# The first half sequence's attention by pairs of heads, with part of its work on GpSimd

### Which function is being tuned?

```python
# q, k, v: 4 x 8 heads x 768 x 64; mem_k, mem_v: 8 per head
scores = scale * np.matmul(q_c, k_full.transpose(0, 1, 3, 2))
scores = scores - np.max(scores, axis=-1, keepdims=True)
a = np.exp(scores)
a = a / (np.sum(a, axis=-1, keepdims=True) + 1e-09)
out[:, :, c_start:c_end] = np.matmul(a, v_full)
...
h = x @ w_in                                      # 512 -> 2048
g = np.maximum(h, 0.0) + alpha * np.minimum(h, 0.0)
x = g @ w_out                                     # 2048 -> 512
...
h = x @ w_in                                      # second layer, 512 -> 2048
g = h * (1.0 / (1.0 + np.exp(-1.702 * h)))
x = g @ w_out
```

### Which lines change?

The first half sequence's attention is done by pairs of heads and chunks of 32 queries, as that of all later tiles is. Its two row operations that take a whole pair's scores are shared out: the subtraction of the row maximum is on GpSimd for all four pairs, the scaling by the inverse sum on GpSimd for pairs 0 and 1. The loads of queries and keys and those of values are separate for these four pairs. The first tile's up products use other PSUM banks, so that blocks 4 and 5 wait for no earlier block to be read. In the first tile the next half sequence's pairs are scored after steps 5, 11, 17 and 23 (before: 0, 6, 12 and 18), and the filler matmuls are placed anew. Weight blocks are split at other points. The windows' mask, their buffers and their input tensor are gone.

```diff
-EARLY = 5
-EARLY_AT = [1, 2, 3, 4, HEADS - 1, HEADS + 1, HEADS + 1, HEADS + 1]
+FIRST_SCORES_AT = [5, 11, 17, 23]
+EARLY_HIGH, EARLY_LOW = 6, 5
 EARLY_LOADS = 9
...
+LOWERED_BY_POOL = (0, 1, 2, 3)
+SCALED_BY_POOL = (0, 1)
...
-    return 2 * i - 12 if i >= len(EARLY_AT) else {5: 0, 6: 2, 7: 3}[i]
+    return {5: 0, 6: 2, 7: 4}.get(i, 2 * i - 8)
...
-        windows = "p (w k) -> p w k"
-        pt_pair = pt[:, :, :].rearrange("p e n -> p (e n)")[:, 0:TURNED]
         pair_bank = [p_score, p_turn]
-        score_bank, turn_bank = [p_score, p_y[0]], [p_turn, p_y[1]]
-        first_bank = [p_h[0], p_h[1], p_y[2], p_y[3]]
-
-        first_loaded, x_part_done = [sem(f"first_loaded{h}") for h in range(HEADS)], sem("x_part_done")
+        early_bank = [p_y[0:2], p_h]
+        first_bank = [p_y[2], p_y[3], p_score, p_turn]
+
+        values_loaded = [sem(f"values_loaded{p}") for p in range(PAIRS)]
...
+            def load_early(n):
+                sp.dma_start(pair_raw[:, n, 0:PV], pair_qkv[n, :, 0:PV]).then_inc(pair_loaded[n], DMA)
+
+            def load_early_values(n):
+                sp.dma_start(pair_raw[:, n, PV:PAIR], pair_qkv[n, :, PV:PAIR]).then_inc(values_loaded[n], DMA)
+
...
-            load_first(0)
-            load_first(1)
-            load_first(2)
+            load_early(0)
+            load_early(1)
+            load_early_values(0)
             load_weights(0)
-            load_first(3)
+            load_early_values(1)
+            load_early(2)
             load_weights(1)
-            load_first(4)
+            load_early(3)
             load_weights(2)
-            load_first(5)
+            load_early_values(2)
             load_weights(3)
-            load_first(6)
-            load_first(7)
+            load_early_values(3)
             sp.dma_start(alpha_sb[:, :], alpha).then_inc(alpha_loaded, DMA)
             load_weights(4)
-            load_pair_in(0, 0, wait=False)
             load_weights(5)
             load_weights(6)
-            load_pair_in(1, 1, wait=False)
+            load_pair_in(PAIRS, 0)
             load_weights(7)
+            load_pair_in(PAIRS + 1, 1)
             load_weights(8)
-            tile(0, weights=True)
+            tile(0, first=True)
...
-            for h in range(CLEARED):
-                pool.memset(raw_first[h][D:P, 0:VO], 0.0).then_inc(rows_cleared, 1)
...
+            def lower(n):
+                if n in LOWERED_BY_POOL:
+                    pool.wait_ge(shifted, n + 1)
+                    pool.tensor_tensor(by_row(n), by_row(n), each_row(pair_shift, n), ALU.add).then_inc(lowered, 1)
+
+            def scale(n):
+                if n in SCALED_BY_POOL:
+                    pool.wait_ge(inverted, n + 1)
+                    pool.tensor_tensor(by_row(n), by_row(n), each_row(pair_inv, n), ALU.mult).then_inc(probs_ready, 1)
+
+            lower(0)
+            lower(1)
+            scale(0)
+            scale(1)
+            split_weights(0)
+            lower(2)
+            split_weights(1)
+            lower(3)
+            scale(2)
+            split_weights(2)
+            scale(3)
+            split_weights(3)
+            split_weights(4)
...
+            def copy_turned(n, p, early=False):
+                act.wait_ge(turned, n + 1)
+                if not (early and n < 2):
+                    act.wait_ge(head_ready, n - 1)
+                low, high = early_bank[p % 2] if early else pair_bank
+                act.activation(turned_of(p)[:, 0:2 * P], low[:, 0:2 * P], ACT.Copy).then_inc(pt_done, 1)
+                act.activation(turned_of(p)[:, 2 * P:TURNED], high[:, 0:P], ACT.Copy).then_inc(pt_done, 1)
+
+            def take_early(n):
+                act.wait_ge(head_ready, n + 1)
+                for e in range(2):
+                    for b in range(2):
+                        last = act.activation(by_chunk(x_hi, n, e, b), by_head(early_bank[n % 2], e, b), ACT.Copy)
+                    last.then_inc(x_half_done, 1)
...
+            exponentials(0, 0)
+            exponentials(1, 1)
+            split_weights(0)
+            copy_turned(0, 0, early=True)
+            take_early(0)
+            copy_turned(1, 1, early=True)
+            take_early(1)
+            split_weights(1)
+            exponentials(2, 2)
+            split_weights(2)
+            exponentials(3, 3)
+            split_weights(3)
+            copy_turned(2, 2, early=True)
+            take_early(2)
+            copy_turned(3, 3, early=True)
+            take_early(3)
+            split_weights(4)
+            split_weights(5)
...
+            def mask_scores(n, p, part, early=False):
+                dve.wait_ge(score_ready, n + 1)
+                if not (early and n < 2):
+                    dve.wait_ge(turned, n - 1)
                 for e in range(2):
...
-                dve.wait_ge(shifted, HEADS + n + 1)
+                if early and n in LOWERED_BY_POOL:
+                    return
+                dve.wait_ge(shifted, n + 1)
                 dve.tensor_tensor(by_row(p), by_row(p), each_row(pair_shift, p), ALU.add).then_inc(lowered, 1)
...
+                dve.wait_ge(sum_guarded, n + 1)
                 dve.reciprocal(pair_inv[:, p % 2, :], pair_total[:, p % 2, :]).then_inc(inverted, 1)
-                dve.wait_ge(inverted, HEADS + n + 1)
+                if early and n in SCALED_BY_POOL:
...
+            def split_early(n):
+                for e in range(2):
+                    dve.wait_ge(x_half_done, 2 * n + e + 1)
+                    for b in range(2):
+                        last = dve.tensor_tensor(by_chunk(x_lo, n, e, b), by_head(early_bank[n % 2], e, b),
+                                                 by_chunk(x_hi, n, e, b), ALU.subtract)
+                last.then_inc(x_part_done, 1)
...
+            mask_scores(0, 0, 0, early=True)
+            mask_scores(1, 1, 0, early=True)
+            normalise(0, 0, early=True)
+            normalise(1, 1, early=True)
+            split_early(0)
+            mask_scores(2, 2, 0, early=True)
+            split_early(1)
+            mask_scores(3, 3, 0, early=True)
+            normalise(2, 2, early=True)
+            normalise(3, 3, early=True)
+            split_early(2)
+            split_early(3)
...
+            def score(n, p, early=False):
+
+                pe.wait_ge(pair_loaded[p], DMA * (n // PAIRS + 1))
+                if early and n:
+                    pe.wait_ge(masked, 2 * n)
+                elif n == PAIRS:
+                    pe.wait_ge(g_done, H_FREE + AHEAD)
+                elif not early:
+                    pe.wait_ge(head_taken, n)
                 for g in range(QUADS):
...
+            def turn(n, p, early=False):
+
+                pe.wait_ge(probs_ready, n + 1)
+                if early and n >= 2:
+                    pe.wait_ge(x_part_done, n - 1)
+                low, high = early_bank[n % 2] if early else pair_bank
                 for g in range(QUADS):
...
-                if first and AHEAD <= f < AHEAD + 2:
-                    pe.wait_ge(g_done, H_FREE + f - AHEAD + 1)
-                elif not (first and f < AHEAD):
+                if first and f in (2, 3):
+                    pe.wait_ge(masked, 2 * PAIRS)
+                elif not (first and f < AHEAD + 2):
...
-            for h in range(HEADS + 3):
-                if h < HEADS:
-                    keep_clock(BEFORE_SCORE.get(h, 0))
-                    score_first(h)
-                if h == 2:
-                    pe.wait_ge(ident_ready, 1)
-                if 2 <= h < HEADS + 2:
-                    keep_clock(BEFORE_TURN.get(h - 2, 0))
-                    turn_first(h - 2)
-                if h >= 5:
-                    half, chunk = BESIDE[h - 5]
-                    up(0, 2 * half, True, [chunk])
-                    up(0, 2 * half + 1, True, [chunk])
-                if 2 <= h < HEADS + 2:
-                    keep_clock(BEFORE_VALUES[h - 2] if h - 2 < len(BEFORE_VALUES) else 0)
-                    values_first(h - 2)
+            keep_clock(12)
+            score(0, 0, early=True)
+            keep_clock(5)
+            score(1, 1, early=True)
+            pe.wait_ge(ident_ready, 1)
+            keep_clock(14)
+            turn(0, 0, early=True)
+            keep_clock(3)
+            values(0, 0, early=True)
+            keep_clock(3)
+            score(2, 2, early=True)
+            turn(1, 1, early=True)
+            keep_clock(3)
+            values(1, 1, early=True)
+            keep_clock(4)
+            up(0, 0, True, [0])
+            score(3, 3, early=True)
+            up(0, 0, True, [1])
+            keep_clock(12)
+            up(0, 1, True, [0])
+            up(0, 1, True, [1])
+            turn(2, 2, early=True)
+            up(0, 2, True, [0])
+            values(2, 2, early=True)
+            up(0, 2, True, [1])
+            turn(3, 3, early=True)
+            up(0, 0, True, [2])
+            values(3, 3, early=True)
+            up(0, 1, True, [2])
+            up(0, 2, True, [2])
```

(144 more changed lines are left out.)

155 lines of the change are left out of this document (26 added, 129 removed).

### What does the profiler show before the change?

One profiled execution on the slowest core, in us unless ns is written; L12 is line 12 of the kernel. 1 busy time (PEld: TensorE's weight loads), 2 busy tenths in 40 slices (PEclk: granted clock), 3 DMA queues, 4 the chain that ended last, 5 costly groups with the idle time before them and its releaser, 6 DMA issues.

```text
span 1097.3 us, 20617 instructions
## 1 busy us (share of the span) xinstructions
PE 1082.6 (99%) x8043; PEld 978.0 (89%) x8043; DVE 704.4 (64%) x1022; ACT 416.6 (38%) x734; POOL 413.8 (38%) x323
## 2 busy tenths in 40 slices
PE   8899999999999999999999999999999999999997
PEld 7799999999999999999999988888888888888886
DVE  7665554555545646535635344778987698797778
ACT  7543333333333333333333145335345244344330
POOL 5561232333343333313326222454333273334234
PEclk9899999999999999999999999999999999999999
DMA  9540533544535435413333076666777666677545
GB/s 268 180 182 1 182 127 122 193 155 167 186 104 193 153 116 212 135 60 129 121 129 137 1 259 192 192 194 191 261 220 255 196 190 198 194 240 220 167 143 171
DMA packets 80853, 184.75 MB, mean 168 GB/s; under 512 B 5504, under 2 KB 10624, under 8 KB 80768
## 3 DMA queue, kind: packets, MB, share of 16 engines
q1 hardware_dynamic: 63616, 145.78, 41.1%
q10 hardware_dynamic: 17152, 37.75, 9.4%
HBM read 141.57 MB, written 41.94 MB: 167 GB/s over the span
## 4 chain that ended last, share of the span: by engine, by line
PE 94%; DVE 3%; issue 1%; ACT 1%; POOL 0%; POOLq 0%; DVEq 0%; ACTq 0%
PE p_h L1212 8%; PE p_y L1230 8%; PE p_y L1232 8%; PE p_y L1231 8%; PE p_h L1214 8%; PE p_h L1213 8%; PE p_y L1240 6%; PE p_y L1241 6%; PE p_y L1242 6%; PE p_h L1241 3%; PE p_h L1240 3%; PE p_h L1242 3%; PE p_score L1191 2%; PE p_score L1241 2%; PE p_turn L1241 2%; PE p_turn L1240 2%
## 5 line engine op out<-in xcount | busy, mean ns | idle before, releaser
L537 POOL TENSOR_TENSOR gs_lo<-hidden,gs_hi 128x1024 fp32r<-128x1024 f32 x60 | 154.5, 2578 | 273.8 <-ACT gs_hi L744 273.8
L465 POOL TENSOR_TENSOR g_lo<-g_raw,g_hi 128x384 fp32r<-128x384 f32 x112 | 121.0, 1080 | 312.9 <-ACT g_hi L627 312.8
L893 DVE TENSOR_SCALAR g_raw<-p_h,alpha_sb 128x384 f32<-128x384 f32 x126 | 77.5, 615 | 222.5 <-PE p_h L1214 218.9
L1230 PE MATMUL p_y<-g_hi,w_hi 128*128 128x384 f32 x512 | 176.1, 344 | 0.1
L1212 PE MATMUL p_h<-x_hi,w_hi 128*128 128x384 f32 x504 | 173.3, 344 | 0.0
L1232 PE MATMUL p_y<-g_hi,w_lo 128*128 128x384 f32 x512 | 171.5, 335 | 0.0
L1231 PE MATMUL p_y<-g_lo,w_hi 128*128 128x384 f32 x512 | 171.1, 334 | 0.0
L1214 PE MATMUL p_h<-x_hi,w_lo 128*128 128x384 f32 x504 | 169.3, 336 | 0.0
L1213 PE MATMUL p_h<-x_lo,w_hi 128*128 128x384 f32 x504 | 169.2, 336 | 0.0
L627 ACT ACTIVATE g_hi<-g_raw 128x384 fp32r<-128x384 f32 x128 | 67.2, 525 | 258.3 <-DVE g_raw L895 258.3
L1240 PE MATMUL p_y<-gs_hi,down_ring 128*128 128x512 f32 x336 | 130.9, 390 | 0.9 <-DVE rest L1009 0.9
(11 more groups left out here) (147 smaller groups left out, 2016.6 us busy)
## 6 DMA issues: line engine op xcount, KB each, us to landing
up_ring<-pairs SPq DMA_DIRECT2D x84, 512.0 KB, 4.3
down_ring<-pairs SPq DMA_DIRECT2D x84, 512.0 KB, 4.3
pair_raw<-pair_qkv SPq DMA_DIRECT2D x28, 960.0 KB, 6.3
pairs<-pair_split ACTq DMA_DIRECT2D x16, 1024.0 KB, 5.0
pairs<-pair_split ACTq DMA_DIRECT2D x16, 768.0 KB, 3.6
w_ring<-weights SPq DMA_DIRECT2D x16, 512.0 KB, 5.3
w_raw<-halves ACTq DMA_DIRECT2D x16, 512.0 KB, 7.2
x<-y_out SPq DMA_DIRECT2D x32, 192.0 KB, 3.0
```

Source lines behind the costliest of these rows:

```text
L465: pool.tensor_tensor(g_lo[:, f % GRING, :], g_raw[:, f % 2, :], g_hi[:, f % GRING, :], ALU.subtract).then_inc(g_lo_done, 1)
L537: pool.tensor_tensor(gs_lo[:, j], source, gs_hi[:, j], ALU.subtract).then_inc(gs_lo_pool, 1)
L893: dve.tensor_scalar(g, h, 0.0, alpha_sb[:, f:f + 1], ALU.min, ALU.mult).then_inc(part_done, 1)
L1230: pe.matmul(o, w_hi[:, f, cols], g_hi[:, s, :], start=(f == 0), stop=False)
```

### What were the times without the change?

| | |
|---|---|
| time, median of 3 | 1098.57 us (1098.45 to 1100.66) |
| time of the profiled execution | 1099.06 us |
| its span | 1097.3 us |
| PE busy | 1082.6 us (99%) |
| DVE busy | 704.4 us (64%) |
| ACT busy | 416.6 us (38%) |
| POOL busy | 413.8 us (38%) |
| chain that ended last, by engine | PE 94%, DVE 3%, issue 1%, ACT 1% |

### Faster or slower?

Faster: a run takes 0.54% less time than it did.

The changed kernel took 1094.85 us (median of 7, 1092.88 to 1095.92), the kernel before 1100.11 us beside it (median of 7, 1098.45 to 1105.71). The ratio is 0.9946, 95% interval 0.9925 to 0.9967: 5.9 us faster by the ratio, 5.3 us by the medians. The profiled execution took 1093.39 us, with a span of 1091.6 us against 1097.3.

What follows compares the result with a forecast made beforehand. It took the kernel to be bound by TensorE (99% busy) except at its start. Down products 8.2 us earlier, less 1.9 and 0.3 us given back, made 6.0 us gained: 1092.5 us, 1088.5 to 1097.5 in 8 of 10.

Steps and rivals of the forecast that it cites:

- The faster first attention as a source: First attention by pairs: last x_lo handed over at about 33 us instead of about 37.0, 4 us gained.
- GpSimd is the tight engine, and block 5 sets the end: GpSimd's low weight blocks 4 and 5 follow the last pair, ending near 36.5 and 39.5 us; block 5 sets the end.
- The start at 43.5 us: First down matmul on TensorE, after block 5's matmuls (2.1 us) and one pair's scores (1 us): 8.2 us earlier than 51.68.
- Half clock gone: Before the down products: most of a stretch with granted clock 0.72, a matmul taking 0.52 us, would go.
- The work given back: Next pair's turn and values behind the first down product, about 1.9 us, and 0.3 us at the second tile's border.

Runs made afterwards that it cites:

- the kernel with more fillers: The changed kernel with 12 more filler matmuls on zeros in TensorE's 2.2 us wait for low weight block 2: 1093.56 us, ratio 0.994.

### Why was the prediction right, and where its reasons were not?

The predicted 1092.5 us (1088.5 to 1097.5) held: 1094.85 us were measured, ratio 0.9946 (0.9925 to 0.9967). The forecast gain was 6.0 us, the measured one 5.9 us by the ratio; the time itself came 2.35 us above the forecast, 1.54 us of it because the kernel before took 1100.11 us beside it and not 1098.57. The size of the gain was right; the account of where it comes from was not, and errors in its terms cancelled by luck.

In what follows, x_lo is the low part of the first tile's x, the output of the first attention; with the last x_lo that attention is over. The down products are the stretch from which on TensorE hardly stops.

- **The main cause.** The gain comes from the later scoring of the next half sequence's pairs in the first tile. Before, TensorE waited 3.22 us at 42 to 45 us for that next pair's scaled scores, then ran up block 5 at the half clock (0.52 us a matmul instead of 0.33) and only after the pair's values began the down products, at 51.68 us. With that order changed alone in the kernel before, and the first attention left head by head, the first down matmul started at 44.59 us and the kernel took 1093.25 us, ratio 0.9937 (0.9921 to 0.9954). The whole change gave 44.66 us and 0.9946.
- **The faster first attention as a source.** The prediction had the pairs hand over the last x_lo 4 us earlier, as a main part of the earlier start of the down products. This step failed. It came 2.75 us earlier (34.27 instead of 37.02 us), and in the profiled execution none of that reached the down products: they started no earlier than with the order changed alone. With the attention by pairs and the old order the ratio was 0.9978 (0.996 to 0.9996), some 2.4 us, in a variant that also had to postpone the up products of two blocks. Measured so, the parts do not add: 6.9 us for the order, 2.4 us for the pairs, 5.9 us for both, each the ratio's distance from 1 times the time before.
- **Where the 2.75 us went.** From the last x_lo to the first down matmul it takes 10.39 us in the changed kernel and 7.35 us with the order alone, 3.04 us more. VectorE's first activation starts 2.77 us after its last x_lo instead of 1.00, since TensorE is still at five groups of postponed up matmuls, begun at 31.98 us and most of them at half clock, and comes to the last chunk of x only at 36.26 us (+1.77). The four activations, with low parts between them, take 6.83 us (37.04 to 43.87) instead of 5.93 (38.24 to 44.17) (+0.90). And the next pair's scores come after them instead of before (0.79 us from the last activation to the down matmul, instead of 0.42: +0.37). The sum is 3.04 us. The half clock is not all of it: with the row operations back on VectorE, in an execution at full clock, the same stretch still took 9.66 us (34.22 to 43.88), and there TensorE waited for the low parts of weight blocks 4 and 5.
- **"GpSimd is the tight engine, and block 5 sets the end"** was half right. At full clock TensorE did wait 0.56 and 1.10 us for low blocks 4 and 5. But GpSimd had been idle for 5.46 us before low block 4 (5.45 us in that execution at full clock), until ScalarE had made the block's high part behind its copies for the last pair. So these blocks come late by ScalarE's order and not by GpSimd's load, and the end of the attention still counts through them. When pair 2's values were multiplied ahead of up block 2, the last x_lo, low block 4 and the first down matmul all came 0.9 us earlier than in the other execution at full clock, and the kernel took 1091.6 us, ratio 0.9922 (0.9905 to 0.9939), against 1093.25 us with the order alone. ScalarE was idle for 2.71 us up to 28.15 us; whether an earlier split of block 4 there would gain was not tried.
- **The start at 43.5 us** does not come out of its own terms: low block 5 at 39.5 us, 2.1 us of matmuls and 1 us of scores make 42.6 us. In the profiled execution low block 5 ended at 40.53 us, up block 5 began at 40.59, just behind block 4, and then TensorE waited 1.05 us for VectorE's fourth activation, which the prediction did not have. The start came at 44.66 us, 1.2 us later than stated.
- **Half clock gone.** The prediction had most of a stretch at the low clock disappear. It went from 40 to 50 us (granted clock 0.72 before, 1.00 after) but came back between 32.4 and 35.6 us, and in another profiled execution of the same kernel from about 28 to 38 us. That one had a span of 1094.3 us instead of 1091.6 and its first down matmul at 47.25 us instead of 44.66. Six of the changed kernel's 13 executions, at a mean clock of 0.998 to 1.000, took 1092.36 to 1093.39 us, the seven at 0.994 or 0.995 took 1094.85 to 1096.14 us. With the order alone the clock stayed full and four times lay within 0.3 us.
- **The work given back** (1.9 us for the next pair's turn and values behind the first down matmul, 0.3 us at the border to the second tile) was mis-sized. From the first down matmul to the second tile's first up matmul it takes 64.26 us before and 65.61 us after, 1.35 us more. The postponed turn and values take about 0.5 and 0.85 us at full clock; the 1.9 us had been read where they ran in part at the half clock, and no loss at the border is seen. So too early a start (1.2 us) and too much given back (0.9 us) nearly cancelled.
- **GpSimd's share** was not needed: with all eight row operations on VectorE the kernel took 1092.79 us, ratio 0.9932 (0.9915 to 0.9949), and the last x_lo came at 34.22 us against 34.27.

### What carries over to other kernels?

Where an engine-bound stretch begins behind a preparation, ask first which work ahead of its first instruction is not needed for it: moving one pair's turn and values behind the first down product gave as much as the rewriting of the attention and the move together. A chain made shorter gives little where the next links start only behind it: here matmuls were postponed into the time won, and a weight split stood behind the chain in another engine's order. Take the time from the chain's end to the bound engine's start in both traces, see what each engine waits for in it, and run each part of a two-part change alone. Price a moved piece at the clock it will run at, not at the one where it was read.

### What did the runs show of the hardware?

- The same VectorE operation took up to twice as long while GpSimd split weights beside it. The subtraction of the row maximum from a pair, in the kernel before, with GpSimd busy from 37.60 to 46.88 us:

```profile
40.39 1.15 DVE L863 TENSOR_TENSOR attn<-attn,pair_shift 128x384 f32<-128x384 f32 x1
```

and in the changed kernel, with GpSimd idle from 48.61 to 51.64 us:

```profile
49.08 0.56 DVE L841 TENSOR_TENSOR attn<-attn,pair_shift 128x384 f32<-128x384 f32 x1
```

  The Trainium skill's page "GPSIMD Engine Reference", section "1. Specifications", says that GpSimd's SBUF interfaces are shared with VectorE and that instructions of VectorE with two SBUF inputs contend with it; this operation has two such inputs, and the trace agrees, 1.15 against 0.56 us. The loss is not fixed: with the order alone the same operation took 0.63 us at 48.89 us, with GpSimd at its splits from 48.37 us on. GpSimd itself took 0.83 us for it (mean of four).
- The clock fell to half although TensorE had no idle stretch above 1.31 us before it (the kernel with more fillers, half clock from 32 to 36 us). What ran before were short matmuls on pairs, with weights of 64x64 and 32 columns. The same matmuls ran in the kernels with the row operations on VectorE and with pair 2's values first, and there the granted clock stayed at 1.00. So they do not suffice for a fall; what decides it is open, and filling one wait of 2.21 us did not prevent it.
- The first loads ran faster in the changed kernel: 412 GB/s from 5 to 10 us against 268. The attention's inputs now come in loads of 576 and 384 KB on all 128 partitions; before they were pieces of 224 KB on 64 partitions and 128 KB on 128. The weight loads between them are of 512 KB in both. That the shape does it was not tried, and TensorE waited only 0.3 us for these loads before.
